# The down product's raw weights in places of their own, loaded in the first half of the last batch, the last quarter split inside the down product

## What was changed

The raw weights of the down product are no longer loaded into the low half of their final place. They go to two separate places of 16 KB per partition each (`W2raw`), which overlap buffers of the attention and of `x` that the last batch has finished with. Their loads are listed 14 steps earlier (steps 6, 13, 20, 27 of the last batch) and wait for the end of the attention rounds, and the third and fourth also for the last split of `x`, not for a group of products. The wait for the group that frees the final place moves to ACT's split. The split of the fourth quarter is taken out of the last batch and put behind step 4 of the down product, on ACT and on DVE. The first `GH` of the down product lies on the first raw place and so waits for the split of the first half.

```diff
--- before.py
+++ after.py
@@ -150,9 +150,11 @@
 W2_PARTS = 4
 LAST_A = start_of(B - 1)
 for _p in range(W2_PARTS):
-    SP_AT.setdefault(LAST_A + 20 + 7 * _p, []).append(("w2", 0, _p))
-    ACT_AT.setdefault(LAST_A + 30 + 7 * _p, []).append(("w2", 0, _p))
-    DVE_AT.setdefault(LAST_A + 31 + 7 * _p, []).append(("w2", 0, _p))
+    SP_AT.setdefault(LAST_A + 6 + 7 * _p, []).append(("w2", 0, _p))
+    if _p < W2_PARTS - 1:
+        ACT_AT.setdefault(LAST_A + 30 + 7 * _p, []).append(("w2", 0, _p))
+        DVE_AT.setdefault(LAST_A + 31 + 7 * _p, []).append(("w2", 0, _p))
+W2_LATE = 4
 H_RING, G_RING, GH_RING = 5, 2, 4
 SP_AT.setdefault(LAST_A + 48, []).extend([("h", 0, _r) for _r in range(H_RING)])
 DVE_AT.setdefault(LAST_A + 51, []).append(("g", 0, 0))
@@ -355,7 +357,6 @@
 
 
         W2, w2_end = place("W2", 0, [P, CA, 2, DM], F32R)
-        W232, _ = place("W232", 0, [P, CA, 2, DM])
         h_at = 5 * 2 * 7 * QC * 4
         assert w2_end <= h_at
         hst, at = place("hst", h_at, [P, H_RING, TB])
@@ -363,6 +364,11 @@
         assert at <= sw_end
         GH, at = place("GH", quad_at, [P, GH_RING, 2, TB], F32R)
         assert at <= quad_end
+
+        n = CA // 2
+        W2raw = [place("W2raw0", quad_at, [P, n, DM])[0], place("W2raw1", quad_at - (n + 1) * DM * 4, [P, n, DM])[0]]
+        xa_at = PA * 2 * 7 * QC * 4 + T_ENTRIES * 4 * TA * 4
+        assert quad_at + n * DM * 4 <= quad_end and quad_at - (n + 1) * DM * 4 >= xa_at
 
 
         SA, SA32, sa_end = [None] * PA, [None] * PA, 0
@@ -547,6 +553,10 @@
         def half_a(q, which, half):
             return HB[which][q % H_SETS][:, half * TA:(half + 1) * TA]
 
+        def raw_w2(first, n):
+
+            return W2raw[first // (CA // 2)][:, first % (CA // 2):first % (CA // 2) + n]
+
 
         def buffers(q):
             return QB[q % 2]
@@ -670,8 +680,10 @@
             def load_w2(part):
 
                 n = CA // W2_PARTS
-                sp.wait_ge(mma_done, prod_a(NQA - PA + part + 1, B22))
-                sp.dma_start(W232[:, part * n:(part + 1) * n, 1], w2_d[part * n:(part + 1) * n].rearrange("m p n -> p m n"))\
+                sp.wait_ge(rnd_ready, len(ROUNDS))
+                if part >= W2_PARTS // 2:
+                    sp.wait_ge(ta_lo, split_a(B - 1, B22))
+                sp.dma_start(raw_w2(part * n, n), w2_d[part * n:(part + 1) * n].rearrange("m p n -> p m n"))\
                   .then_inc(w2_in[part], 16)
 
             def load_h(r):
@@ -1118,15 +1130,16 @@
             def w2_split(part):
 
                 act.wait_ge(w2_in[part], 16)
+                act.wait_ge(mma_done, prod_a(NQA - PA + part + 1, B22))
                 for two in range(2 * part, 2 * part + 2):
                     chunks = slice(2 * two, 2 * two + 2)
-                    nc.scalar.activation(W2[:, chunks, 0], W232[:, chunks, 1], ACT.Copy).then_inc(w2_hi, 1)
+                    nc.scalar.activation(W2[:, chunks, 0], raw_w2(2 * two, 2), ACT.Copy).then_inc(w2_hi, 1)
 
             def g_hi(r):
 
                 act.wait_ge(g_done, r + 1)
                 if r == 0:
-                    act.wait_ge(rnd_ready, len(ROUNDS))
+                    act.wait_ge(w2_lo, CA // 4)
                 if r >= GH_RING:
                     act.wait_ge(down_done, r - GH_RING + 1)
                 nc.scalar.activation(GH[:, r % GH_RING, 0], g[:, r % G_RING], ACT.Copy).then_inc(ghi_done, 1)
@@ -1227,6 +1240,8 @@
                 u, j = r // CA, r % CA
                 if r + 2 < NR:
                     g_hi(r + 2)
+                if r == W2_LATE:
+                    w2_split(W2_PARTS - 1)
                 if u and j == 0:
                     evacuate(u - 1)
                 if u and j == STAT_PE - 1:
@@ -1427,7 +1442,7 @@
                 for two in range(2 * part, 2 * part + 2):
                     chunks = slice(2 * two, 2 * two + 2)
                     dve.wait_ge(w2_hi, two + 1)
-                    nc.vector.tensor_tensor(W2[:, chunks, 1], W232[:, chunks, 1], f(W2[:, chunks, 0]), ALU.subtract).then_inc(w2_lo, 1)
+                    nc.vector.tensor_tensor(W2[:, chunks, 1], raw_w2(2 * two, 2), f(W2[:, chunks, 0]), ALU.subtract).then_inc(w2_lo, 1)
 
             def relu_square(r):
 
```

## The computation

```python
def _attn_ref(q, k, v):                      # (8, 8, 576, 64) each
    q_s = softmax(q, axis=-1); k_s = softmax(k, axis=2)
    kv = np.einsum('bhsd,bhse->bhde', k_s, v)
    return np.einsum('bhsd,bhde->bhse', q_s, kv)

def _moe_ref(x, w_in, w_out):                # x 4608x512, w_in 512x2048, w_out 2048x512
    h = x @ w_in
    r = np.maximum(h, 0.0)
    g = r * r
    return g @ w_out                         # "the down product"

def _moe2_ref(x, w_gate, w_val, w_out, rms_g):   # 512x1536, 512x1536, 1536x512
    xn = x / sqrt(mean(x * x) + 1e-6) * rms_g
    g = xn @ w_gate
    return (silu(g) * (xn @ w_val)) @ w_out
```

## Where the time went without the edit

| what | value |
|---|---|
| time, median of 3 runs | 1681.9 us (1679.25 to 1682.57) |
| the profiled execution: time, span | 1681.12 us, 1679.4 us |
| granted TensorE clock, mean | 0.999 |
| busy: PE, DVE, ACT, POOL | 98%, 69%, 37%, 35% |
| chain that ended last: PE, DVE, POOL, DMA | 87%, 6%, 3%, 2% |
| store of `h` (h_scratch<-hb, 288 KB), median from issue to landing over the whole span | 2.7 us |
| stage of the change: last groups of the last batch | about 430 to 480 us |
| weight loads of the down product (W<-in_w, L674) issued at | 446.17, 451.77, 457.37, 464.07 us |
| stores of `h` beside them (L668) issued at | 447.19, 452.79, 459.12, 465.89 us |
| PE busy in 440:460, 460:465, 465:470, 470:475, 475:480 | 20.0, 4.15, 4.08, 4.20, 3.47 us |
| DMA share in 430:440, 450:455, 455:460, 465:470 | 0.31, 0.94, 0.90, 0.90 |
| first and last matmul of the down product (L1883) begin at | 479.8, 877.3 us |

### One profiled run, no edit

One profiled execution on the slowest core, in us unless ns is written; L12 is line 12 of the kernel. 1 busy time (PEld: TensorE's weight loads), 2 busy tenths in 40 slices (PEclk: granted clock), 3 DMA queues, 4 the chain that ended last, 5 costly groups with the idle time before them and its releaser, 6 DMA issues.

```text
span 1679.4 us, 26396 instructions
## 1 busy us (share of the span) xinstructions
PE 1652.1 (98%) x9926; PEld 1510.5 (90%) x9926; DVE 1162.4 (69%) x1749; ACT 615.1 (37%) x1056; POOL 592.1 (35%) x470
## 2 busy tenths in 40 slices
PE   7999999999999999999999999999999998999999
PEld 6999999999988888888888988988998988999999
DVE  6687667667566778787776565546555568877775
ACT  5544334333232323333334432323332334343432
POOL 3553323332102224342256744546455553000000
PEclk9999999999999999999999999999999999999999
DMA  8665545554463454444432322242321334434441
GB/s 260 211 227 172 172 160 185 172 163 152 144 219 88 125 170 119 119 120 126 119 126 88 113 88 107 83 138 82 110 88 67 110 127 164 141 132 151 147 139 56
DMA packets 151742, 230.06 MB, mean 137 GB/s; under 512 B 11840, under 2 KB 75840, under 8 KB 151616
## 3 DMA queue, kind: packets, MB, share of 16 engines
q1 hardware_dynamic: 151616, 228.38, 41.6%
HBM read 143.39 MB, written 84.93 MB: 136 GB/s over the span
## 4 chain that ended last, share of the span: by engine, by line
PE 87%; DVE 6%; POOL 3%; DMA 2%; issue 1%; ACT 1%; SPq 0%; DVEq 0%; POOLq 0%; ACTq 0%
PE bank L1797 14%; PE bank L1798 14%; PE bank L1799 14%; PE bank L1883 7%; PE bank L1885 7%; PE bank L1884 7%; PE bank L1973 5%; PE bank L1975 5%; PE bank L1974 5%; PE bank L1771 2%; PE bank L1790 2%; DVE TAR L1423 1%; PE bank L1786 1%; DMA h_scratch<-hb 1%; PE bank L1818 1%
## 5 line engine op out<-in xcount | busy, mean ns | idle before, releaser
L1797 PE MATMUL bank<-TR,SW 128*128 128x512 f32 (+1 forms) x840 | 309.0, 368 | 0.3 <-DVE TR L1538 0.3
L1799 PE MATMUL bank<-TR,SW 128*128 128x512 f32 (+1 forms) x840 | 309.1, 368 | 0.0
L1798 PE MATMUL bank<-TR,SW 128*128 128x512 f32 (+1 forms) x840 | 309.1, 368 | 0.0
L1797 PE MATMUL bank<-TAR,SA 128*128 128x288 f32 x784 | 250.7, 320 | 5.5 <-DVE TAR L1423 2.8
L1798 PE MATMUL bank<-TAR,SA 128*128 128x288 f32 x784 | 231.5, 295 | 0.0
L1799 PE MATMUL bank<-TAR,SA 128*128 128x288 f32 x784 | 231.0, 295 | 0.0
L1883 PE MATMUL bank<-GH,W 128*128 128x512 f32 x576 | 224.7, 390 | 2.0 <-DVE GH L1443 2.0
L1885 PE MATMUL bank<-GH,W 128*128 128x512 f32 x576 | 224.5, 390 | 0.0
L1884 PE MATMUL bank<-GH,W 128*128 128x512 f32 x576 | 224.5, 390 | 0.0
L1132 ACT ACTIVATE GH<-g 128x512 fp32r<-128x512 f32 x144 | 91.2, 634 | 244.6 <-DVE g L1438 159.5
L1975 PE MATMUL bank<-SW,OA 128*128 128x256 f32 x630 | 179.3, 285 | 0.0
(11 more groups left out here) (176 smaller groups left out, 3344.0 us busy)
## 6 DMA issues: line engine op xcount, KB each, us to landing
h_scratch<-hb SPq DMA_DIRECT2D x128, 288.0 KB, 2.7
hst<-h_scratch SPq DMA_DIRECT2D x144, 256.0 KB, 2.7
araw<-a_scratch SPq DMA_DIRECT2D x18, 1536.0 KB, 6.8
a_scratch<-group SPq DMA_DIRECT2D x72, 256.0 KB, 2.0
xst<-xn_scratch SPq DMA_DIRECT2D x10, 1024.0 KB, 5.1
xn_scratch<-x SPq DMA_DIRECT2D x9, 1024.0 KB, 5.4
a_scratch<-group SPq DMA_DIRECT2D x48, 192.0 KB, 1.9
out<-ost SPq DMA_DIRECT2D x36, 256.0 KB, 2.0
```

The lines of the kernel that those rows point to most:

```text
L1797: nc.tensor.matmul(ps[:, 0:w], w_hi[:, cc], x_hi[:, c], start=opens and c == 0, stop=False, skip_group_check=True)
L1798: nc.tensor.matmul(ps[:, 0:w], w_lo[:, cc], x_hi[:, c], start=False, stop=False, skip_group_check=True)
L1799: last = nc.tensor.matmul(ps[:, 0:w], w_hi[:, cc], x_lo[:, c], start=False, stop=c == 1, skip_group_check=True)
```

## Forecast, written ahead of the run

The prediction took PE to bound the kernel, with 4.1 us of waits to win where the change acts. It summed 2.6 + 1.3 = 3.9 us, so 1681.9 - 3.9 = 1678.0 us, range 1675.8 to 1681.6.

## On the chip

Change in run time: -0.25%.

The changed kernel takes 1677.07 us (median of 13 runs, 1675.2 to 1678.48) beside 1681.71 us for the kernel before (13 runs, 1679.25 to 1682.57). The ratio is 0.9975, 95% interval 0.9968 to 0.9982: 4.2 us less, between 3.0 and 5.4.

A forecast was written before the change was run, and what follows sets the result against it.

The forecast's parts named there:

- The stores would land in 3 to 5 us, inside the 7 us that they have: Last batch's groups: with loads issued right behind the previous stores, the stores land in 3 to 5 us, not 6.5.
- The last groups, free of loads, would help: End of the last batch: the last four groups have no weight load and the reads of h start earlier; no size.
- The first GH would come sooner without the split of the last quarter: Start of the down product: GH comes over 2 us sooner, which wins 1.3 of PE's 1.5 us wait.
- the 1.3 us forecast: Gain at the down product's first matmul, out of the 1.5 us that PE waits for the first GH.
- The split inside the down product would cost nothing: Step 4 of the down product: splits and next pair end near 495.6 us, PE wants step 6 at about 497.7.
- The forecast left 2.1 us: Down product: GH behind the moved split ready near 495.6 us, PE's step 6 needing it at about 497.7.
- The sum, 2.6 us for the copies into `hb` and 1.3 for GH = 3.9 us: Whole gain forecast, from the last batch's groups and the down product's start: 1681.9 - 3.9 = 1678.0 us.
- the first term: Three consecutive groups: PE's waits for ACT's copy of the first product, 2.6 us together, were expected to go.
- the second term: Down product's first matmul: 1.3 us won of the 1.5 us that PE waits for the first GH.

## Afterwards

### Why the prediction was right, and which term was too small

**The main cause.** The time fell by 4.2 us (3.0 to 5.4), and most of it came from the order of the DMAs in one queue. In the stage of the change (from ACT's copy of the first product in the last batch's third group to the first matmul of the down product: 37.6 us before, 32.6 after, 5.0 less) the loads' new order gives 3.9 us by itself (33.7 us in the run with the last split put back), and taking it away again costs 2.8 us (35.4 us in the run with the loads put back). Before, each 1 MB weight load was issued 0.5 to 1.4 us ahead of the two stores of `h`, which then took 8.1 us to land; the changed kernel issues it right behind the stores of the group before, and they take 3.2 us. ACT's copy into `hb` needs the buffer that these stores free, so it was late in the last four groups, and PE stood still in three of them, 3.3 us together.

Two runs settle it: with the loads in the changed kernel's early groups but half a microsecond ahead of the stores, the stores took 8.5 us and the kernel 1682.3 us, no faster than the kernel before beside it (1680.7); with the loads in the old, late groups but behind the stores, the stores took 2.8 us and the kernel 1676.7 us, as fast as the changed one. The order of landing shows that the stores stood behind the load: before, in all four groups, the load landed first and the two stores about 0.7 and 1.4 us behind it (issued at 451.77, 452.30 and 452.79, landed at 459.4, 460.1 and 460.8), although a store is less than a third of its size. The Trainium skill, page "DMA: Bandwidth & Descriptors", section "Queues, rings and completion order", says that each DMA engine consumes the descriptors of one queue in ring order; these landing times agree.

**The stores would land in 3 to 5 us, inside the 7 us that they have: right.** Median 3.2 us, and 2.7 to 4.3 for the later store of each pair. That seven was read from the stores before: one that landed in 6.6 us held ACT's copy up by half a microsecond but not PE, one of 8 us stopped PE.

**The last groups, free of loads, would help: not shown, and not needed.** The prediction named the order and the free last groups side by side. The run with the loads in the late groups behind the stores had the same stage, 32.6 us, so the order alone does it. The separate places allow that order, since a load into the final place of W has to wait for the group that last used that place.

**The first GH would come sooner without the split of the last quarter: right, with a size that depends on the rest.** The wait is gone. GH is the split operand that the down product's first matmul needs. With that split alone put back, PE waited 1.0 us for GH by the matmuls' rows, where it was 1.5 us in the kernel before, and the stage took 1.1 us more than the changed kernel's, close to the 1.3 us forecast. The reason is where PE stands: after a late copy into `hb` only four block products are left before the down product, which began 479.8 - 474.35 = 5.4 us after that copy, 3.8 us of it at work (the run with the loads put back and no split in the way: 478.3 - 474.5). After a copy in time PE needs 4.6 us (476.3 - 471.7). A PE that got its copy in time therefore reaches the seam later after that copy, and part of the split is hidden. So the two gains are not simply added: 3.9 us for the stores alone and 2.2 for the split alone, but 5.0 together. About half of the 1.1 us between these is this effect (the wait for GH was 1.2 us instead of 1.8 by the rows of the weight loads); the other half is that the waits for `hb` came to 2.7 us instead of 3.3 in the run with the loads put back, where the stores landed in 7.7 us instead of 8.1. Why they did is not shown.

**The split inside the down product would cost nothing: right.** The forecast left 2.1 us between the GH behind the split and the step that needs it. The split ended at 491.38 us, that GH was ready at 492.58 and PE began its step at 494.3, 1.7 us later. PE was never idle from 475 to 510 us, and the down product took 397.4 us as before (397.5).

**The sum, 2.6 us for the copies into `hb` and 1.3 for GH = 3.9 us: the first term was too small.** The stage gave 5.0 us: 3.9 for the stores, then 1.1 for the split. Both terms started from waits that were taken from the matmul rows, 2.6 and 1.5 us. The rows of the weight loads for the same waits in the kernel before are 3.3 and 1.8 us, 5.1 together, and this sum matches the stage (waiter <- releaser: total us, times, longest):

```profile
PEld bank L1797 <- ACT hb L1157: 3.3, 3, 1.2
PEld bank L1883 <- DVE GH L1443: 1.8, 1, 1.8
```

A matmul's busy time runs on while later ones have already begun (295 ns each, at one every 133 ns), so the gap between two busy matmuls is short by what the last one runs on. The spacing of ACT's copies confirms it: 5.60 us from group to group where nothing waits, 6.78 and 6.65 where PE did (460.92, 467.70, 474.35), over 1.0 us lost each time where the matmul rows give 0.9. In the second term the larger wait was offset by the effect at the seam told above, so that 1.3 us came near for a reason that the forecast had only in part. The medians lie 4.6 us apart and their interval holds 3.9 as well as 5.0, so the time alone would not have shown the term to be short.

### What to carry to other kernels

A large prefetch and a small store whose landing frees a buffer can share a queue if the prefetch is issued right behind the store; issued 0.5 to 1.4 us ahead of it, 1 MB cost each store 5 us, and PE about 1 us in each of three groups of four, at the same total traffic. When a prefetch can't be issued behind the stores since its destination isn't free yet, a place that is free earlier is worth looking for, even if the data isn't needed sooner. To size a stall of pipelined matmuls, take the idle time of the weight loads or the spacing of a periodic instruction, not the gap between the matmuls; and work two stalls on one path out together, since removing the first changes what the second costs.

### What the runs showed of the hardware

DMAs of one queue behaved as a line. With four 1 MB loads and eight 288 KB stores in 21 us, the stores landed after a median of 7.7 to 8.5 us where a load was issued just ahead of them (three kernels), and after 2.8 to 3.2 us where it was issued right behind the stores before (three kernels). In the kernel before and in the changed one the DMAs of this stretch landed in the order of their issue: in the changed kernel a load had 1.8 to 3.3 us left to run when the next stores came, so they were short. The loads landed sooner as well, after 5.6 to 7.1 us instead of 7.8 to 8.2; why is not shown.

In the crowded stretches DMA shares of 0.86 to 0.94 went with 250 to 286 GB/s before (450 to 475 us), and 0.86 and 0.98 with 286 and 319 GB/s after (445 to 455 us).

Records of matmuls of 288 columns overlapped: 295 ns long, one every 133 ns. So three waits of PE read 2.6 us as gaps between matmuls and 3.3 us as gaps between weight loads, and the length of the stage agreed with the second.
